# Attention into two expert layers: transposes of the next head pair moved up a step, bias tables kept, a weight split spread over four pairs

## What was changed

The third and fourth turn (Q) are made in steps 2 and 3 instead of 3 and 4, and are copied out in steps 3 and 4 instead of 4 and 5. All eight bias tables of one batch are kept in SBUF, so that the second four pairs make none. The first dense weights are split in 24 pieces of 171 columns, one in each step of the last four pairs, instead of six pieces of 683 in the last pair.

```diff
-    bias = [[place(f"bias{i}{h}", [P, TC], F32) for h in range(2)] for i in range(2)]
+    bias = [[place(f"bias{i}{h}", [P, TC], F32) for h in range(2)] for i in range(H // 2)]
...
-    TURN_AT = {0: 0, 1: 1, 3: 2, 4: 3}
-    COPY_AT = {1: 0, 2: 1, 4: 2, 5: 3}
+    TURN_AT = {0: 0, 1: 1, 2: 2, 3: 3}
+    COPY_AT = {1: 0, 2: 1, 3: 2, 4: 3}
...
-    def first_piece(n):
-
-        size = -(-8 * 512 // NT)
-        return slice(n * size, min((n + 1) * size, 8 * 512))
+    PIECE_FROM = PAIRS // 2
+    PIECES = (PAIRS - PIECE_FROM) * NT
+
+    def first_piece(i):
+
+        size = -(-8 * 512 // PIECES)
+        return slice(i * size, min((i + 1) * size, 8 * 512))
...
         def bias_table(g, h):
 
-            if g >= 2:
-                pool.wait_ge(biased, 2 * NT * (g - 1))
-            g_.tensor_scalar(bias[g % 2][h][:, :], dist[:, :], slopes[:, 2 * g + h:2 * g + h + 1], 1.0,
+            g_.tensor_scalar(bias[g][h][:, :], dist[:, :], slopes[:, 2 * g + h:2 * g + h + 1], 1.0,
                              ALU.mult, ALU.mult).then_inc(bias_set, 1)
...
-            if n in BIAS_AT and not last:
+            if n in BIAS_AT and g + 1 < H // 2:
                 bias_table(g + 1, BIAS_AT[n])
-            if last and n < NT:
-                src, hi, lo = (x[:, :, :].rearrange("p a c -> p (a c)")[:, first_piece(n)] for x in (raw0, w_hi[0], w_lo[0]))
-                pool.wait_ge(piece_hi, n + 1)
+            if g >= PIECE_FROM and n < NT:
+                i = (g - PIECE_FROM) * NT + n
+                src, hi, lo = (x[:, :, :].rearrange("p a c -> p (a c)")[:, first_piece(i)] for x in (raw0, w_hi[0], w_lo[0]))
+                pool.wait_ge(piece_hi, i + 1)
                 x = g_.tensor_tensor(lo, src, hi.bitcast(F32), ALU.subtract)
-                if n == NT - 1:
+                if i == PIECES - 1:
                     x.then_inc(w_split, 1)
...
-            if last and n < NT:
-                if n == 0:
+            if g >= PIECE_FROM and n < NT:
+                i = (g - PIECE_FROM) * NT + n
+                if i == 0:
                     act.wait_ge(w_in[0], 32)
-                src, hi = (x[:, :, :].rearrange("p a c -> p (a c)")[:, first_piece(n)] for x in (raw0, w_hi[0]))
+                src, hi = (x[:, :, :].rearrange("p a c -> p (a c)")[:, first_piece(i)] for x in (raw0, w_hi[0]))
                 a_.activation(hi, src, ACT.Copy).then_inc(piece_hi, 1)
...
-                    dve.wait_ge(bias_set, 2 * (g + 1))
+                    dve.wait_ge(bias_set, 2 * min(g + 1, H // 2))
...
-                                            bias[g % 2][h][:, table(n)], -SCALE, 3e38, ALU.add, ALU.min,
+                                            bias[g % (H // 2)][h][:, table(n)], -SCALE, 3e38, ALU.add, ALU.min,
```

## The computation

```python
# q, k, v: (2, 8, 768, 64) f32; n_global = 8, n_local = 96
rel = pos[:, None] - pos[None, :]
is_global = pos[None, :] < n_global
is_local = (rel >= 0) & (rel < n_local)
dist = where(is_global & ~is_local, n_local, abs(rel))
slopes = 2.0 ** (-8.0 * (arange(H) + 1) / H)               # one per head, the same in both batches
scores = q @ k.T / sqrt(64) - slopes * dist, masked to is_global | is_local
x = (softmax(scores) @ v) as 1536 rows of 512
# dense experts: 4, each 512 -> 1024 -> 512, all rows, weighted by domain_probs
x = sum_e p[:, e:e+1] * (relu(x @ w1[e]) @ w2[e])
# routed experts: 8, one for each row by argmax of x @ w_gate, scaled by two gates
```

## Baseline

| | |
|---|---|
| time, median of 3 runs | 934.69 us (932.1 to 937.32) |
| profiled execution: its time, its span | 933.28 us, 931.6 us |
| PE busy | 849.1 us (91%) |
| DVE, ACT, POOL busy | 342.4, 265.7, 207.8 us |
| granted TensorE clock over the span | 0.973 of full speed |

### Its profile

How to read it: one execution, slowest core, us unless ns; L and a number is a source line. 1 busy time by engine, 2 the same in 40 slices (tenths; PEclk the granted TensorE clock), 3 DMA queues, 4 the chain that set the end, 5 groups by cost and what they waited for, 6 DMA issues and landing times.

```text
span 931.6 us, 13751 instructions
## 1 busy us (share of the span) xinstructions
PE 849.1 (91%) x4576; PEld 719.5 (77%) x4577; DVE 342.4 (37%) x778; ACT 265.7 (29%) x563; POOL 207.8 (22%) x204
## 2 busy tenths in 40 slices
PE   5888869999999999999999999999940999999996
PEld 3555549899998999989999898999930777777775
DVE  6565642222222222222222222222261525444861
ACT  3666751111011110101111011111120535454852
POOL 4455575013031040050050050000044000011010
PEclk9999989999999999999999999999975899999999
DMA  9554655002002002001000030000008426255741
GB/s 221 102 113 84 179 207 197 26 1 90 0 0 90 0 0 90 0 17 73 0 0 0 0 148 33 0 1 1 1 12 317 174 86 214 80 181 208 281 132 44
DMA packets 80131, 79.24 MB, mean 85 GB/s; under 512 B 53278, under 2 KB 53278, under 8 KB 80096
## 3 DMA queue, kind: packets, MB, share of 16 engines
q1 hardware_dynamic: 75408, 67.74, 23.6%
q0 software_dynamic: 2240, 6.58, 1.8%
q10 hardware_dynamic: 2448, 4.49, 1.5%
HBM read 66.94 MB, written 12.65 MB: 85 GB/s over the span
## 4 chain that ended last, share of the span: by engine, by line
PE 80%; DVE 4%; ACT 3%; DMA 3%; issue 3%; POOL 3%; ACTq 1%; SPq 1%; POOLq 0%; DVEq 0%
PE ps L1175 29%; PE ps L1187 28%; PE ps L1283 9%; PE ps L1271 6%; PE ps L1077 2%; DMA qk<-in_k_dram 2%; ACT w_hi L697 2%; PE ps L1061 1%; POOL sorted_x L580 1%; PE ps L1260 1%; PE ps L1101 1%; PE ps L1219 1%; PE ps L1087 1%; DVE sc L864 1%; PE ps L1254 1%
## 5 line engine op out<-in xcount | busy, mean ns | idle before, releaser
L667 ACT ACTIVATE ht_hi<-ps 128x384 fp32r<-128x384 f32 x128 | 62.9, 492 | 454.3 <-PE ps L1175 454.3
L1175 PE MATMUL ps<-xt_hi,w_hi 128*128 (+1 forms) x512 | 172.8, 337 | 3.7 <-DVEq L927 3.7
L1175 PE MATMUL ps<-xt_hi,w_lo 128*128 (+1 forms) x512 | 172.4, 337 | 0.0
L1175 PE MATMUL ps<-xt_lo,w_hi 128*128 (+1 forms) x512 | 172.3, 337 | 0.0
L1187 PE MATMUL ps<-w_hi,ht_hi 128*128 128x512 f32 x384 | 150.9, 393 | 0.0
L1187 PE MATMUL ps<-w_lo,ht_hi 128*128 128x512 f32 x384 | 150.5, 392 | 0.0
L1187 PE MATMUL ps<-w_hi,ht_lo 128*128 128x512 f32 x384 | 149.5, 389 | 0.0
L943 DVE SCALAR_TENSOR_TENSOR ht_lo<-ps,ht_hi 128x384 fp32r<-128x384 f32 x128 | 71.4, 558 | 199.8 <-ACT ht_hi L667 199.8
L950 DVE SCALAR_TENSOR_TENSOR y<-ps,pn,y 128x512 f32 x96 | 72.1, 751 | 196.4 <-PE ps L1187 196.4
L1175 PEld LDWEIGHTS ps<-xt_hi,w_hi 128*128 128x128 f32 x512 | 96.8, 189 | 5.3 <-issue 4.1
L1175 PEld LDWEIGHTS ps<-xt_lo,w_hi 128*128 128x128 f32 x512 | 96.8, 189 | 1.1
(11 more groups left out here) (147 smaller groups left out, 1043.5 us busy)
## 6 DMA issues: line engine op xcount, KB each, us to landing
raw<-in_moe_w_dram SPq DMA_DIRECT2D x48, 1024.0 KB, 5.9
sorted_x<-fill SPq DMA_DIRECT2D x20, 258.0 KB, 4.1
xs<-sorted_x ACTq DMA_DIRECT2D x17, 258.0 KB, 2.7
qk<-in_k_dram SPq DMA_DIRECT2D x16, 192.0 KB, 3.6
qk<-in_q_dram SPq DMA_DIRECT2D x16, 192.0 KB, 3.9
v_own<-in_v_dram SPq DMA_DIRECT2D x16, 192.0 KB, 2.8
v_near<-in_v_dram SPq DMA_DIRECT2D x16, 120.0 KB, 2.8
v_near<-in_v_dram SPq DMA_DIRECT2D x16, 40.0 KB, 3.0
```

What stands on the lines that cost most here:

```text
L667: a_.activation(ht_hi[:, f, :], ps[:, f % 2, 0:CH], ACT.Relu).then_inc(h_hi, 1)
L1175: last = t_.matmul(ps[:, f % 2, 0:CH], w[hf][:, d, fc], x[:, xc], start=(d == 0 and z == 0), stop=(d == DT - 1 and z == 2))
```

## Expected

Attention was taken to be bound by the loop through SyncE and K in the middle pairs and by GpSimd in the last pair. +3.8 - 5.0 = -1.2 us gave 933.5 us, range 929.5 to 938.0.

## Timing with the edit

The edit cost 0.55% of the run time.

| | before | after |
|---|---|---|
| time, median | 934.7 us (932.1 to 937.95) | 939.57 us (935.02 to 946.0) |
| ratio, 95% interval | | 1.0055 (1.004 to 1.0069) |
| span of the profiled execution | 931.6 us | 938.1 us |
| first dense matmul starts at | 136.95 us | 142.34 us |
| DVE, ACT, POOL busy | 342.4, 265.7, 207.8 us | 340.8, 266.1, 204.7 us |

The forecast was 933.5 us, with a range to 938.0. The kernel became slower by 4.9 us; in the profiled executions 5.4 us of the 6.5 us between the spans lie ahead of the first dense matmul.

A forecast was written before the change was run, and what follows sets the result against it.

The forecast's parts named there:

- The sum, with nothing for pair 0: Attention: +3.8 us in pairs 1 to 5, -5.0 us in the last pair, together -1.2 us; pair 0 has no term.
- A turn in step 2, 0.75 us for each of the pairs 1 to 5 on the loop through K: Middle pairs: the added turn waits for the copy and takes 0.5 us, delaying step 3; 5 x 0.75 = 3.8 us.
- A longer wait for K costs only its length: Step 0 of the middle pairs: the turn leaving step 4 only lengthens TensorE's wait for K; no cost of its own.
- Last pair, 5.0 us given back: Last pair: quarter-width pieces stop GpSimd bounding; six periods give back 3.7 us and the tail 1.3 us.
- the tail behind the last piece: End of the last pair: no longer queued behind GpSimd, it gives back an estimated 1.3 us.
- The rival that the pieces delay VectorE's copies: Steps 1 to 3, pairs 4 and 5: copies delayed, tail gives only 3 us; about 938 us; slower given 0.10.

## Afterwards

### Why the prediction was wrong

The main cause of the loss is the new steps of the turns, the four transposes of the next pair's K and Q (a pair of heads runs in six steps, 0 to 5). With the turns moved alone the kernel took 945.9 us (1.0125 of before), with the bias tables and pieces alone 931.26 us (0.995); together 939.57 us (1.0055). In the profiles of before and after the turns cost 9.4 us, of which 3.8 us had been forecast, and the last pair gave back 4.0 us, of which 5.0 us had been forecast.

- **The sum, with nothing for pair 0: wrong; this is the step that failed.** The prediction counted pairs 1 to 6 and took pair 0 for neutral without a word. In pair 0, K is in SBUF ahead and no wait for K lengthens it, but in the new order every turn waits for the copy of the one before it (1.65, 1.79 and 0.90 us), and the fourth starts about 11 us behind the first in either order. In the old order the step without a turn fits between two turns; in the new one it is left behind the fourth, and all the pairs that follow start later. In the profiles of before and after pair 0 went from 13.75 to 17.59 us. Moving the turns of pair 0 alone made the kernel before slower by 3.7 us (1.0042). Part of the 3.8 us goes with the clock, perhaps by chance: in the profile of before, TensorE's matmuls rose to the upper level 10.8 us behind the first turn, in all the others 15 to 17 us behind it. Among those others pair 0 took 15.12 us twice in the old order and 16.7 to 17.6 us five times in the new one, so that the order by itself shows 1.6 to 2.5 us.
- **A turn in step 2, 0.75 us for each of the pairs 1 to 5 on the loop through K: right.** In this loop the mixing of step 3 (the probabilities multiplied with V) releases V's loads, K's load is issued behind them, and TensorE waits for K in step 0 of the next pair. What pairs 1 to 5 lose shows in those waits, in pairs 2 to 6. The forecast was 3.8 us; the part of pairs 2 to 6 up to the turn of step 0 grew by 3.6 us in the profile after, and by 3.5 to 4.2 us in the three other profiles with the new turns in these pairs and V loaded ahead of K. In one pair, read step by step, the scores of step 3 came 0.88 us later; the copy ahead of the turn ends at 104.94 + 0.55 = 105.49 us in the rows of before, not at the 105.45 us of the prediction. With K loaded ahead of V the wait for K was gone and the kernel took 932.29 us, which shows that the order of the loads on SyncE closes the loop. In the chain of waits after, V's six issues and K's first stand one behind the other on SyncE from 85.80 to 89.39 us, behind the mixing that ended at 85.78 us. The Trainium skill, "DMA: Bandwidth & Descriptors", section "Anatomy of one DMA — SWDGE (gpsimd) path", says that DMA engines do not wait on semaphores and that such waits are held on the issuing sequencer. The section is on loads issued by GpSimd; the trace agrees with it for these loads on SyncE, which waited 52.4 us in all for the mixing of pairs 1 to 5 before V's issues.
- **A longer wait for K costs only its length: wrong, but small.** The prediction said that the turn that leaves step 4 "only lengthens the wait for K", and left the clock out. The longest wait went from 1.0 to 1.6 us. Behind one wait of 1.56 us the granted clock fell, to 0.56 of full speed over a 3 us stretch, and a turn took 0.90 instead of 0.55 us; behind one of 1.38 us it fell again. These two pairs took 0.9 and 1.1 us longer from the turn of step 0 on. The Trainium skill, "TensorE: Matmul & The Clock Gate", section "HAM oscillation — how this bites in real kernels", says that waits for a DMA between groups of matmuls can drop TensorE to its lower clock, so that the next group starts slow. The trace agrees in that the clock fell behind such waits, but the first turn behind the wait of 1.56 us still took 0.52 us, and behind waits of 1.44 to 1.76 us in two other runs the clock did not fall. So the length of the wait alone does not decide it, and what does is not shown. With the waits filled by transposes the clock stayed up in the one profile taken, and pairs 2 to 6 took 1.3 us less; the whole kernel gained 0.7 us, which its interval does not separate from nothing.
- **Last pair, 5.0 us given back: the mechanism was right, the size is 4.0 us.** From its first scores to the first dense matmul it took 20.83 instead of 24.84 us. GpSimd's long pieces left the chain, as forecast, and ScalarE took its place. Up to the last piece the pair gave 3.3 us of the 3.7 us forecast, and the tail behind the last piece 0.75 us of 1.3 us, an estimate for which the prediction showed no rows.
- **The rival that the pieces delay VectorE's copies: not seen.** With tables and pieces alone pairs 2 to 6 took 71.03 us against 71.61 us.

By the profiles, the forecast of -1.2 us becomes +3.8 (pair 0) + 3.6 (the loop in pairs 2 to 6) + 2.0 (the clock in them) - 4.0 (last pair) = +5.4 us at the first dense matmul. What stays open is 1.1 us that the profiled execution lost behind that point, where nothing was changed, and what sets the moment at which the clock rises in an execution, so how much of pair 0's loss is the order alone.

### What to carry to other kernels

When work is moved between steps of a pipeline, ask for each turn of the loop, and for the first one by itself, which chain it lies on: a step that was free of the serial resource (here one bank and its copy) may be the one that hid another step. Work moved ahead of a point that releases a queue of loads lengthens the loop even where it leaves as much slack behind it; then change the order of the queue first (K ahead of V gave 7.3 us here). Of two parts of a change time each alone: one of these two was worth 0.5%, and the other cost more.

### What was not expected of the hardware

At the start of attention TensorE's matmuls ran at the lower level for 10.8 us behind the first turn in the profile of before, but for about 15 to 17 us in the others, two of them with the same instructions in that stretch. Transposes added into the waits of pair 0 did not bring the rise forward: it came about 15 us behind the first turn. In the profile of before the record of the granted clock shows 1.00 in all of this stretch while a turn took 0.90 us; there the durations of the matmuls tell the level, and the record does not.
